# The second product of the shared FFN in plain fp32, from operands that are not split

### Which function is being tuned?

```python
for t in range(S):
    state = alpha[:, :, t, :, None] * state + einsum('bhd,bhe->bhde', k[:, :, t], v[:, :, t])
    y[:, :, t] = einsum('bhd,bhde->bhe', q[:, :, t], state)
...
for e in range(E):                       # 8 experts, 384 tokens each, F = 1024
    h = np.maximum(x[mask] @ w1[e], 0.0)
    out[mask] = h @ w2[e]
...
h = x @ w_in                             # shared FFN, d_ff = 2048
r = np.maximum(h, 0.0)
g = r * r
return (g @ w_out).astype(np.float32)    # the product that is changed
```

### Which lines change?

`wo_hi` and `wo_lo` give way to one fp32 tile `wo`, which is loaded from `w_out` straight, with no pass through `raw`. The square stays in `sq_h`, which now has three buffers and is the stationary operand of `down2`. The copy to `h_hi`, the subtraction to `h_lo` and their semaphores go, and a product of `down2` is one fp32 matmul in the place of three fp32r ones.

```diff
-        wo_hi = sb("wo_hi", [P, FB2 * DM], f32r)
-        wo_lo = sb("wo_lo", [P, FB2 * DM], f32r)
+        wo = sb("wo", [P, FB2 * DM], fp32)
+        sq_h = sb("sq_h", [P, NB, CAP], fp32)
...
-            for n in range(NC + SLOTS, PC_FIX):
-                load_fixed(n)
+            flat_out = w_out.rearrange("p a n -> p (a n)")
+            for n in range(FB2 * DM // PIECE):
+                cols = slice(n * PIECE, (n + 1) * PIECE)
+                sp.dma_start(wo[:, cols], flat_out[:, cols]).then_inc(s_wo, 16)
...
-            for n in range(NC, PC_FIX):
-                low_fixed(n)
...
-                    if what == "up2":
-                        need(pool, s_sqhi, r * FB2 + m + 1)
-                        gp.tensor_tensor(h_lo[:, (FB1 + m) % NB, :], sq_h[:, m % 2, :],
-                                         h_hi[:, (FB1 + m) % NB, :].bitcast(fp32), ALU.subtract).then_inc(s_sqlo, 1)
...
-            act.wait_ge(s_logit, NT)
-            for n in range(NC, PC_FIX):
-                high_fixed(n)
-
...
-                        need(act, s_free, r * UNITS + NB + DB + FB1 + m + 1)
-                        if m >= NB:
-                            need(act, s_b, r * ENDS + FB1 - 1 + m - NB + 1)
-                        sc.copy(h_hi[:, (FB1 + m) % NB, :], sq_h[:, m % 2, :]).then_inc(s_sqhi, 1)
...
                     need(dve, s_relu, r * FB2 + m + 1)
-                    if m >= 2:
-                        need(dve, s_sqlo, r * FB2 + m - 1)
-                    V.scalar_tensor_tensor(sq_h[:, m % 2, :], h_ps[(DB + FB1 + m) % NB][:, 0:CAP], 0.0,
+                    if m >= NB:
+                        need(dve, s_b, r * ENDS + FB1 - 1 + m - NB + 1)
+                    V.scalar_tensor_tensor(sq_h[:, m % NB, :], h_ps[(DB + FB1 + m) % NB][:, 0:CAP], 0.0,
                                            relu_h[:, m % 2, :], ALU.max, ALU.mult).then_inc(s_free, 1)
...
-                    need(pe, s_sqlo, r * FB2 + m + 1)
-                    o = (FB1 + m) % NB
+                    if m == 0:
+                        pe.wait_ge(s_wo, 16 * (FB2 * DM // PIECE))
+                    need(pe, s_free, r * UNITS + NB + DB + FB1 + m + 1)
                     for tb in range(TB):
                         toks = slice(tb * P, (tb + 1) * P)
                         cols = slice(m * DM, (m + 1) * DM)
                         ps = acc_ps[tb][:, 0:DM]
-                        T.matmul(ps, h_hi[:, o, toks], wo_hi[:, cols], start=(m == 0), stop=False)
-                        T.matmul(ps, h_hi[:, o, toks], wo_lo[:, cols], start=False, stop=False)
-                        last = T.matmul(ps, h_lo[:, o, toks], wo_hi[:, cols], start=False, stop=(m == FB2 - 1))
+                        last = T.matmul(ps, sq_h[:, m % NB, toks], wo[:, cols], start=(m == 0), stop=(m == FB2 - 1))
```

More of the change, by code:

```diff
@@ L46, in gla_greedy_moe_ffn_kernel @@
     PC_IN = DB * F2 // PIECE
-    PC_OUT = FB2 * DM // PIECE
-    PC_FIX = PC_IN + PC_OUT
+    PC_FIX = PC_IN
     PC_1 = DB * F1 // PIECE
@@ L197, in gla_greedy_moe_ffn_kernel @@
         relu_h = sb("relu_h", [P, 2, CAP], fp32)
-        sq_h = sb("sq_h", [P, 2, CAP], fp32)
         y_out = sb("y_out", [P, TB, DM], fp32)
@@ L256, in gla_greedy_moe_ffn_kernel @@
         s_relu = sem("s_relu")
-        s_sqhi = sem("s_sqhi")
-        s_sqlo = sem("s_sqlo")
+        s_wo = sem("s_wo")
         s_yev = sem("s_yev")
@@ L289, in piece_of @@
         def piece_of(n):
-            hi, lo, at = (wi_hi, wi_lo, n) if n < PC_IN else (wo_hi, wo_lo, n - PC_IN)
-            return hi[:, at * PIECE:(at + 1) * PIECE], lo[:, at * PIECE:(at + 1) * PIECE]
+            return wi_hi[:, n * PIECE:(n + 1) * PIECE], wi_lo[:, n * PIECE:(n + 1) * PIECE]
         def exp_piece_of(n):
@@ L306, in fixed_at @@
             return c if isinstance(b, int) and b == B - 1 else None
-        assert PC_FIX >= NC + SLOTS and PC_FIX % SLOTS == 0 and PC_EXP % SLOTS == 0 and PC_EXP == 6
+        assert PC_FIX == NC and PC_FIX % SLOTS == 0 and PC_EXP % SLOTS == 0 and PC_EXP == 6
         block = ctx.enter_context(nc.Block())
@@ L345, in load_fixed @@
                 need(sp, s_fix, n - SLOTS + 1)
-                src, at = (w_in, n) if n < PC_IN else (w_out, n - PC_IN)
-                flat = src.rearrange("p a n -> p (a n)")
-                sp.dma_start(raw[:, n % SLOTS, :], flat[:, at * PIECE:(at + 1) * PIECE]).then_inc(s_raw[n % SLOTS], 16)
+                flat = w_in.rearrange("p a n -> p (a n)")
+                sp.dma_start(raw[:, n % SLOTS, :], flat[:, n * PIECE:(n + 1) * PIECE]).then_inc(s_raw[n % SLOTS], 16)
             def turn(b):
@@ L356, in turn @@
                     n = fixed_at(b, c)
-                    if n is not None:
+                    if n is not None and n + SLOTS < PC_FIX:
                         load_fixed(n + SLOTS)
```

### What does the profiler show before the change?

The page is one execution under the profiler, slowest core; times in us unless marked ns, Lnnn a source line. Parts: engine busy times, 40 slices in busy tenths (PEclk is TensorE's granted clock), DMA queues, the critical chain, the costliest instruction groups (busy, mean ns, idle before and its releaser), DMA issues.

```text
span 951.8 us, 18794 instructions
## 1 busy us (share of the span) xinstructions
PE 862.6 (91%) x6536; PEld 811.6 (85%) x6536; DVE 613.7 (64%) x1402; ACT 281.6 (30%) x525; POOL 304.9 (32%) x285
## 2 busy tenths in 40 slices
PE   4999988813399999999999999999999999999996
PEld 4988987812298999999999899988999999999995
DVE  8889999487766755775576558556755763353210
ACT  1212222220313341343225123513432252344332
POOL 5444456450102430342035113402430251242132
PEclk9979997755599999999999999999999999999998
DMA  6766553220400220040012002300310230031000
GB/s 158 188 204 159 154 149 94 91 68 1 157 1 2 85 99 0 25 127 29 0 66 91 25 0 69 113 0 0 115 66 0 65 92 25 1 122 61 1 1 25
DMA packets 50166, 65.02 MB, mean 68 GB/s; under 512 B 30160, under 2 KB 33232, under 8 KB 50128
## 3 DMA queue, kind: packets, MB, share of 16 engines
q1 hardware_dynamic: 47056, 55.08, 19.5%
q0 software_dynamic: 3072, 9.44, 3.1%
HBM read 55.06 MB, written 9.44 MB: 68 GB/s over the span
## 4 chain that ended last, share of the span: by engine, by line
PE 77%; DVE 15%; issue 4%; POOL 1%; DMA 1%; ACT 0%; SPq 0%; DVEq 0%; ACTq 0%; POOLq 0%
PE bank L1016 16%; PE bank L1018 14%; PE bank L1017 14%; PE bank L1093 8%; PE bank L1094 7%; PE bank L1095 7%; PE bank L976 5%; DVE rest L607 5%; DVE a_sb L616 3%; DVE probs L624 2%; PE bank L958 2%; DVE ge L721 1%; PE bank L925 1%; PE bank L1026 1%; PE bank L999 1%
## 5 line engine op out<-in xcount | busy, mean ns | idle before, releaser
L478 POOL TENSOR_TENSOR h_lo<-sq_h,h_hi 128x384 fp32r<-128x384 f32 x128 | 141.1, 1103 | 457.9 <-ACT h_hi L573 457.9
L852 DVE SCALAR_TENSOR_TENSOR sq_h<-bank,relu_h 128x384 f32<-128x384 f32 x128 | 71.2, 556 | 126.5 <-ACT relu_h L568 121.9
L1016 PE MATMUL bank<-x_hi,wi_hi 128*128 128x384 f32 x384 | 132.4, 345 | 0.4 <-DVE x_lo L846 0.4
L1093 PE MATMUL bank<-wo_hi,h_hi 128*128 128x384 f32 x384 | 132.5, 345 | 0.0
L1018 PE MATMUL bank<-x_hi,wi_lo 128*128 128x384 f32 x384 | 129.6, 337 | 0.0
L1017 PE MATMUL bank<-x_lo,wi_hi 128*128 128x384 f32 x384 | 129.3, 337 | 0.0
L1094 PE MATMUL bank<-wo_lo,h_hi 128*128 128x384 f32 x384 | 129.1, 336 | 0.0
L1095 PE MATMUL bank<-wo_hi,h_lo 128*128 128x384 f32 x384 | 128.9, 336 | 0.0
L573 ACT CAST h_hi<-sq_h 128x384 fp32r<-128x384 f32 x128 | 65.7, 513 | 150.4 <-DVE sq_h L852 146.3
L568 ACT ACTIVATE relu_h<-bank 128x384 f32<-128x384 f32 x128 | 62.5, 489 | 98.7 <-PE bank L1018 98.7
L560 ACT ACTIVATE h_hi<-bank 128x384 fp32r<-128x384 f32 x64 | 31.5, 492 | 173.0 <-PE bank L1018 173.0
(11 more groups left out here) (158 smaller groups left out, 1710.5 us busy)
## 6 DMA issues: line engine op xcount, KB each, us to landing
raw<-in_w SPq DMA_DIRECT2D x48, 512.0 KB, 4.3
a_sb<-in_alpha SPq DMA_DIRECT2D x48, 96.0 KB, 2.3
k_sb<-in_k SPq DMA_DIRECT2D x48, 96.0 KB, 2.3
q_sb<-in_q SPq DMA_DIRECT2D x48, 96.0 KB, 2.3
v_sb<-in_v SPq DMA_DIRECT2D x48, 96.0 KB, 2.7
x_rows<-x_row SPq DMA_DIRECT2D x24, 192.0 KB, 1.9
raw<-in_w_in SPq DMA_DIRECT2D x6, 512.0 KB, 4.1
raw<-in_w_out SPq DMA_DIRECT2D x6, 512.0 KB, 3.6
```

The lines of the kernel that those rows point to most:

```text
L478: gp.tensor_tensor(h_lo[:, (FB1 + m) % NB, :], sq_h[:, m % 2, :], h_hi[:, (FB1 + m) % NB, :].bitcast(fp32), ALU.subtract).then_inc(s_sqlo, 1)
L852: V.scalar_tensor_tensor(sq_h[:, m % 2, :], h_ps[(DB + FB1 + m) % NB][:, 0:CAP], 0.0, relu_h[:, m % 2, :], ALU.max, ALU.mult).then_inc(s_f ...
L1016: T.matmul(ps, w_hi, m_hi_, start=start, stop=False)
L1093: T.matmul(ps, h_hi[:, o, toks], wo_hi[:, cols], start=(m == 0), stop=False)
```

### How fast was the old version?

| | before |
|---|---|
| time, median of 3 | 950.26 us (946.77 to 951.88) |
| the profiled execution | 951.88 us, span 951.8 us |
| PE busy | 862.6 us (91%) |
| PEld busy | 811.6 us (85%) |
| DVE busy | 613.7 us (64%) |
| ACT busy | 281.6 us (30%) |
| POOL busy | 304.9 us (32%) |
| mean granted clock | 0.943 |

### What was expected?

The prediction took TensorE's matmuls to bound the kernel while the experts run. A cost of 56 us for down2's products, less 2 us gained ahead of the experts, gave 1004 us, range 990 to 1014 us.

### What happened to the run time?

Run time went up by 4.2%.

| | before | after |
|---|---|---|
| time, median | 951.07 us (946.77 to 952.53) | 990.62 us (986.64 to 992.28) |
| ratio | 1 | 1.042 (1.038 to 1.046) |
| the profiled execution, span | 951.8 us | 990.5 us |
| PE busy | 862.6 us | 914.1 us |
| PEld busy | 811.6 us | 762.6 us |

The account below looks back on a forecast made before the run.

Parts of the forecast that it names:

- Slower by two passes of two cycles a column: In down2, each plain fp32 product becomes two passes of about 333 ns, 0.667 us a product against 0.52 us before.
- What the two cycles were read from: Attention records: 128 fp32 columns last 272 ns, 24 bf16 columns 174 ns, so over two cycles a column; two taken.
- The copies and subtractions taken off ScalarE and GpSimd in the experts bring nothing: In the experts, TensorE's matmuls fill 89.7 of 90 us, so the removed copy and subtraction are off the path.
- The load of `w_out`: Loading w_out straight has the whole first expert layer in which to land.
- The size of the cost, +56 us for the products: In down2, 384 products at 0.667 us in place of 0.52 us each add 56 us.
- What comes back ahead of the experts, 2 us: Six splits of w_out leave ScalarE and GpSimd; DVE's search sets the pace there, so only 2 us is gained.
- The way to the other side, one cycle a column and 884 us: In down2, 346 ns a product saves 66 us, about 884 us or more; faster by over 0.5% had chance 0.09.

### Why was the prediction right, and where it was off?

**Slower by two passes of two cycles a column: right, and the main cause.** The forecast was that each plain fp32 product becomes two passes that stream a column in two cycles, which costs more than three fp32r matmuls of one cycle a column. That is four cycles for three. The trace after shows two records for each of the 384 products, 0.646 us a product against 0.52 us. With the moving columns of this product halved, a pass fell from 0.323 to 0.163 us, which is two cycles a column. With the three fp32r matmuls and the copy and subtraction that feed them put back, and the rest of the change kept, the kernel took 941.7 us against 990.6 us for the change and 950.1 us for the kernel before. The part of the experts was 46.8 us shorter in that run, and in the changed kernel TensorE is busy 90.0 of 90 us there, so the passes are the cause and no wait is. The Trainium skill, "FP8 and Floating Point Precision", TensorE Precision Notes, puts true fp32 at four passes through the array. At one cycle a column, the rate of the fp32r matmuls here, that makes four cycles a column, and the trace agrees: it shows two records of two cycles each.

**What the two cycles were read from: thin, but it held.** No distance of starts before could give the rate, so the forecast took it from the lengths of records, 272 ns for 128 columns in fp32 against 174 ns for 24 columns in bf16, though these lengths are modelled. One of its rows even spoke the other way: 16 of the 128-column records start within 0.9 us, some 59 ns apart, and one behind the other that would be near one cycle a column (53 ns). The trace shows what they are: they use 48 rows and start in pairs, one pair every 112 ns. And 96 columns in fp32 have records of 275 ns where the weight loads, 111 ns apart, set the pace. The lengths of 272, 326 and 486 ns for 128, 192 and 384 columns then lay 0.83 to 0.84 ns a column apart, so the reading was right.

**The copies and subtractions taken off ScalarE and GpSimd in the experts bring nothing: right.** They were 68 and 154 us of busy time with those ahead of the experts. PE was busy 89.7 us of 90 before and 90.0 after, so at most 0.3 us in 90 could be had. The load of `w_out` cost nothing, as forecast: TensorE has no wait for it.

**The size of the cost, +56 us for the products: mis-sized.** It was built as 320 ns of columns and 13 ns on top for each pass, as the fp32r matmuls have (173 ns for 160 ns of columns). The plain passes have only 3 ns on top, 323 ns in all, so a product costs 0.126 us more and not 0.147 us: 384 x 0.126 = 48.4 us. The experts' part grew by 45.0 us. Of the missing 3.4 us, 2.4 us are small waits of TensorE for VectorE in the kernel before, which the changed kernel does not have. With the three fp32r matmuls, the copy and the subtraction put back they were 0.4 us, so it was not the work taken off the two engines that ended them; what did was not traced.

**What comes back ahead of the experts, 2 us: mis-sized, the gain was 8.3 us.** The step that failed was to read VectorE's busy share between 223 and 240 us as work that the change would hardly touch, and not to look at the stretch from 190 to 206 us. There GpSimd subtracted the parts of `w_out`, and VectorE's operations of 0.26 and 0.36 us lasted 1.9 to 2.5 us beside it. Without the subtractions VectorE came to its first count 11.7 us sooner, and 3.5 us of that went into a longer wait for the first tokens. With the subtractions kept and only the matmul changed, the kernel took 997.5 us and the stretch from the logits to the experts stayed at 62.9 us (62.6 before); with the subtractions cut to 8 columns as well, and ScalarE's copies kept, it took 986.3 us and the stretch 51.0 us. So it was GpSimd, not ScalarE and not the loads. The Trainium skill, "SBUF — State Buffer", section "Who interferes with whom", says that VectorE and GpSimd share a pair of ports as a lock that one instruction holds until it ends. The rows agree: one cast, tensor_scalar or tensor_tensor of VectorE gets through per subtraction, 2.3 us apart, while a subtraction takes 11.72/5 = 2.34 us. A reduction in the same stretch kept its 0.35 us, so not every operation of VectorE is held up.

**The way to the other side, one cycle a column and 884 us: it did not come.** A pass would then have lost 0.080 us with half the columns, and it lost 0.160 us.

Together: the forecast was 1004 us, from a gain of 2 us and a cost of 56 us, and 990.6 us were measured, just inside its lower bound of 990 us. So +54 us was forecast, +39.6 us measured by the medians and +38.7 us by the two spans. The two terms err the same way, by 11 us (56 against 45) and 6.3 us (2 against 8.3), and the attention's end, 2.0 us later in the profiled run, takes back a little: 54 - 11 - 6.3 + 2.0 = 38.7 us.

### What carries over to other kernels?

A plain fp32 product with many moving columns costs TensorE four cycles a column, and a product split into three fp32r matmuls costs three and some overhead (0.646 against 0.52 us for 384 columns here). So the split pays as long as the engines that make the parts are off the path, and their busy time is no reason to give it up. When a change takes work away from GpSimd, look for the stretches where VectorE's operations last longer than elsewhere for the same shape: that is where time can come back, if VectorE sets the pace there.

### What did the runs show of the hardware beyond that?

The overhead of a pass differs: 13 ns for an fp32r matmul of 384 columns, 3 ns for a plain fp32 pass of 384 or of 192 columns.

Part of the gain on the search was lost again in the gather of the first expert's tokens. TensorE waits 11.8 us for it after (12.1 and 12.5 us in the two other kernels that load `w_out` straight), and 8.3 us before (8.5 us in both kernels that load it through the slots). The timeline of GpSimd after, and then in the kernel whose subtractions were cut to 8 columns:

```profile
236.17 1.15 POOL L462 DMA_INDIRECT xg<-x_rows,ids_next  x1 [46.14 <-DVE ids_next L798]
237.10 3.50 DVE L812 TENSOR_TENSOR w_lo<-raw,w_hi 128x1024 fp32r<-128x1024 f32 x3
237.62 1.52 POOL L462 DMA_INDIRECT xg<-x_rows,ids_next  x1 [0.31 <-issue]
...
239.45 1.96 POOL L462 DMA_INDIRECT xg<-x_rows,ids_next  x1 [0.30 <-issue]
```

```profile
233.56 1.16 POOL L470 DMA_INDIRECT xg<-x_rows,ids_next  x1 [33.53 <-DVE ids_next L810]
...
235.01 0.95 POOL L470 DMA_INDIRECT xg<-x_rows,ids_next  x1 [0.30 <-issue]
235.18 3.50 DVE L824 TENSOR_TENSOR w_lo<-raw,w_hi 128x1024 fp32r<-128x1024 f32 x3
236.27 0.96 POOL L470 DMA_INDIRECT xg<-x_rows,ids_next  x1 [0.30 <-issue]
```

After, the second gather starts 0.52 us behind the start of VectorE's subtractions and not 0.17 us ahead of it, and takes 1.52 and the third 1.96 us where the other kernel has 0.95 and 0.96 us. To run beside VectorE's subtractions is not enough for that: the third gather of the other kernel does so too. Why GpSimd starts the first one 0.99 us after the indices are written (235.01 + 0.17 to 236.17) and not 0.30 us (233.09 + 0.17 to 233.56) was not tried and stays open, and with it whether the start is the cause of the longer gathers.
